# Gates as one more column of the row scratch, in place of gate sums on TensorE

**Trace summary.** How to read it: one execution, slowest core, us unless ns; L and a number is a source line. 1 busy time by engine, 2 the same in 40 slices (tenths; PEclk the granted TensorE clock), 3 DMA queues, 4 the chain that set the end, 5 groups by cost and what they waited for, 6 DMA issues and landing times.

```text
span 1054.4 us, 19374 instructions
## 1 busy us (share of the span) xinstructions
PE 1029.6 (98%) x5964; PEld 842.0 (80%) x5965; DVE 713.8 (68%) x762; ACT 539.0 (51%) x855; POOL 687.8 (65%) x500
## 2 busy tenths in 40 slices
PE   8899999999999999999999999999999999999996
PEld 7678777888888888888888888787888888888884
DVE  6999988878877887888778878675442524344221
ACT  2756675557655665566556766534342414334221
POOL 2799888887988898879887999525423334244111
PEclk9899999999999999999999999899999999999999
DMA  8612111111111111112110100735505243350100
GB/s 317 229 41 73 48 41 41 41 63 58 40 40 40 49 70 40 40 40 80 40 40 0 41 1 16 278 117 186 199 25 197 72 165 99 128 200 30 41 19 27
DMA packets 29818, 87.22 MB, mean 83 GB/s; under 512 B 4248, under 2 KB 4376, under 8 KB 27216
## 3 DMA queue, kind: packets, MB, share of 16 engines
q1 hardware_dynamic: 21152, 67.77, 18.2%
q0 software_dynamic: 4880, 12.59, 3.6%
q10 hardware_dynamic: 3744, 6.33, 1.6%
HBM read 76.19 MB, written 13.89 MB: 85 GB/s over the span
## 4 chain that ended last, share of the span: by engine, by line
PE 87%; DVE 4%; POOL 2%; ACT 2%; SPq 2%; issue 1%; DMA 1%; ACTq 0%; DVEq 0%; POOLq 0%
PE bank L577 22%; PE bank L601 15%; PE bank L769 14%; PE bank L747 14%; PE bank L605 7%; PE bank L756 2%; DVE work L1226 2%; PE bank L515 2%; PE bank L546 2%; PE bank L630 1%; PE bank L785 1%; PE bank L727 1%; DMA win_raw<-in_moe_w_in 1%; PE bank L542 1%; PE bank L554 1%
## 5 line engine op out<-in xcount | busy, mean ns | idle before, releaser
L1226 DVE RECIPROCAL work<-work 128x256 f32<-128x256 f32 x192 | 328.0, 1730 | 40.1 <-POOL work L1072 40.1
L1072 POOL TENSOR_TENSOR work<-work 128x512 f32<-128x512 f32 x96 | 144.0, 1500 | 59.2 <-ACT work L879 58.9
L601 PE MATMUL bank<-wout_hi,g_hi 128*128 128x512 f32 x384 | 156.1, 406 | 0.0
L1122 POOL DMA_INDIRECT out<-e_y_sb,slot_token x29 | 30.5, 1052 | 185.5 <-ACT e_y_sb L998 174.2
L601 PE MATMUL bank<-wout_lo,g_hi 128*128 128x512 f32 x384 | 151.0, 393 | 0.0
L1077 POOL TENSOR_TENSOR work<-work 128x512 f32<-128x512 f32 x96 | 135.0, 1406 | 8.8 <-ACT work L887 7.7
L894 ACT CAST g_hi<-work 128x512 fp32r<-128x512 f32 x96 | 59.9, 624 | 151.3 <-DVE work L1236 151.3
L1080 POOL TENSOR_TENSOR work<-work 128x512 f32<-128x512 f32 x96 | 132.0, 1375 | 7.5
L1084 POOL TENSOR_TENSOR g_lo<-work,g_hi 128x512 fp32r<-128x512 f32 x96 | 124.8, 1300 | 16.9 <-ACT g_hi L894 16.9
L1398 DVE TENSOR_TENSOR h_lo<-bank,h_hi 128x512 fp32r<-128x512 f32 x58 | 37.3, 685 | 119.7 <-ACT h_hi L982 119.7
L747 PE MATMUL bank<-w_parts,x_hi 128*128 x432 | 114.3, 396 | 0.3 <-DVE x_lo L1391 0.3
(11 more groups left out here) (181 smaller groups left out, 1731.8 us busy)
## 6 DMA issues: line engine op xcount, KB each, us to landing
raw<-in_moe_w SPq DMA_DIRECT2D x16, 2048.0 KB, 8.8
att<-in_heads SPq DMA_DIRECT2D x20, 1024.0 KB, 4.8
x_scratch<-tile_rows ACTq DMA_DIRECT2D x24, 256.0 KB, 2.3
win_raw<-in_moe_w_in SPq DMA_DIRECT2D x8, 512.0 KB, 13.6
wout_raw<-in_moe_w_out SPq DMA_DIRECT2D x8, 512.0 KB, 15.7
first_att<-in_heads SPq DMA_DIRECT2D x6, 512.0 KB, 9.1
att<-in_heads SPq DMA_DIRECT2D x2, 512.0 KB, 5.4
rows<-x_scratch,slot_token POOLq DMA_INDIRECT x32, 3.4
```

Of the source, the lines that this page charges most:

```text
L601: nc.tensor.matmul(acc[c][:], g_hi[:, f % 2, c * P:(c + 1) * P], wt[:, f, :], start=(f == 0 and n == 0), stop=False)
L1072: nc.gpsimd.tensor_tensor(h_den[:, s], h_den[:, s], h_q2[:, s], ALU.add).then_inc(den_ready, 1)
L1226: nc.vector.reciprocal(den, den).then_inc(recip_done, 1)
```

**Starting point.**

- three runs: 1053.69, 1054.8, 1055.24 us
- profiled execution: 1056.17 us; its span 1054.4 us
- TensorE (PE) busy: 1029.6 us, 98% of the span
- VectorE (DVE) busy: 713.8 us, 68%
- GpSimd (POOL) busy: 687.8 us, 65%
- ScalarE (ACT) busy: 539.0 us, 51%
- PE in the chain that ended last: 87%
- mean granted TensorE clock: 0.989

**Task.**

```python
x = attention(q, k, v)                    # 3072 tokens x 512
h = x @ w_in                              # 512 -> 2048
x = rational(h) @ w_out                   # -> 512

logits = x @ w_gate + modality_bias[modality_id]
e_idx = np.argmax(logits, axis=1)
probs = np.exp(logits - logits.max(-1, keepdims=True))
probs /= probs.sum(-1, keepdims=True) + 1e-09
gate_w = probs[np.arange(N), e_idx]       # = 1 / sum of exp, one number per token
for e in range(8):
    mask = e_idx == e
    h = np.maximum(x[mask] @ w1[e], 0.0)  # 512 -> 1024
    out[mask] = gate_w[mask, None] * (h @ w2[e])
```

**Patch.** The scratch gets a 513th column. ScalarE stores the gate of every token there by a DMA of 24 single elements per partition. Before that, in the dense stage, it stores the modality values there, so that the early gathers read a column that has been written. Each gather brings the gate along in its row of 513, and ScalarE copies it from there into `slot_gate` ahead of the copy of the block's transposed rows; the early blocks keep their own gates. `sum_gates`, its operands, and the wait for its result go. The gathers from block 2 on wait for the gate store, and the later ones for the copy of the gate out of the buffer that they overwrite, where they waited for the transposes. VectorE works the gates out earlier. Its low part of the second early block's rows now waits for the row stores.

```diff
-    x2_dram = nc.dram_tensor("x2_scratch", [N, DM], F32, kind="Internal").ap()
+    x2_dram = nc.dram_tensor("x2_scratch", [N, DM + 1], F32, kind="Internal").ap()
...
-        rows = sb("rows", [P, 2, DM], F32, late)
+        rows = sb("rows", [P, 2, DM + 1], F32, late)
@@ TensorE
-            def sum_gates(half):
-                pe.wait_ge(gates_laid, half + 1)
-                for t in range(half * TILES // 2, (half + 1) * TILES // 2):
-                    m = nc.tensor.matmul(bank_a[1][:, 64:128], r_in_slot[:, t, :], r_gates[:, t].rearrange("p a b -> p (a b)"),
-                                         start=(t == 0), stop=(t == TILES - 1))
-                if half == 1:
-                    m.then_inc(gates_summed, 1)
...
             early_down(1, lambda: transpose_rows(2, 0, 2))
-            sum_gates(0)
-            sum_gates(1)
             pe.wait_ge(table_ready, 1)
@@ ScalarE
-                    act.dma_start(x2_dram[bass.ds(at(g, GC, c) * P, P), :], tile_rows[:, c]).then_inc(x2_stored, 16)
+                    act.dma_start(x2_dram[bass.ds(at(g, GC, c) * P, P), 0:DM], tile_rows[:, c]).then_inc(x2_stored, 16)
...
             group(0, first=True)
+            act.wait_ge(bias_step, 2)
+            act.dma_start(x2_dram.rearrange("(t p) w -> p t w", p=P)[:, :, DM:DM + 1], modality_f[:].unsqueeze(2),
+                          allow_slow_non_contiguous=True).then_inc(gates_stored, 16)
...
-            def high_rows(j):
+            def high_rows(j, s=None):
                 act.wait_ge(e_xT, opened(j + 1))
+                if s is not None:
+                    nc.scalar.copy(slot_gate[:, bass.ds(j, 1)], rows[:, s, DM:DM + 1]).then_inc(gate_copied, 1)
                 nc.scalar.copy(x_hi[:], bank_xT[:].rearrange("d (k t) -> d k t", k=KT)).then_inc(e_x_hi, 1)
...
             early_relu(1, 1)
+            act.wait_ge(gate_worked, 1)
+            act.dma_start(x2_dram.rearrange("(t p) w -> p t w", p=P)[:, :, DM:DM + 1], r_gate[:].unsqueeze(2), allow_slow_non_contiguous=True).then_inc(gates_stored, 16)
             split_high(act, 1, 1, 1)
...
-            high_rows(2)
+            high_rows(2, 0)
             gate_out(1, 1, None)
-            act.wait_ge(gates_ready, 1)
             split_high(act, 2, 1, 1)
             act.wait_ge(table_ready, 1)
             act.wait_ge(e_h, opened(6))
-            high_rows(3)
+            high_rows(3, 1)
@@ GpSimd
             pool.wait_ge(x2_stored, opened(16 * TILES))
+            pool.wait_ge(gates_stored, 32)
             pool.wait_ge(e_xT, opened(1))
             gather(2)
...
             pool.wait_ge(table_ready, 1)
-            pool.wait_ge(e_xT, opened(3))
+            pool.wait_ge(gate_copied, opened(1))
             gather(4)
...
                 if j + 3 <= BLOCKS:
-                    pool.wait_ge(e_xT, opened(j + 2))
+                    pool.wait_ge(gate_copied, opened(j + 2 - EARLY))
                     gather(j + 3)
@@ VectorE
             dve.wait_ge(e_x_hi, opened(2))
+            dve.wait_ge(x2_stored, opened(16 * TILES))
...
+            dve.wait_ge(exp_ready, 1)
+            rest = slice(TILES - GC, TILES)
+            done(nc.vector.tensor_reduce(r_gate[:, rest], r_exp[:, rest], AX_X, ALU.add))
+            done(nc.vector.tensor_scalar(r_gate[:, rest], r_gate[:, rest], 1e-9, None, ALU.add))
+            nc.vector.reciprocal(r_gate[:, rest], r_gate[:, rest]).then_inc(gate_worked, 1)
             split_low(dve, 2, 0, 0, (1, 2, 3))
...
             low_hidden(1)
-            for i in range(2):
-                ts = slice(i * TILES // 2, (i + 1) * TILES // 2)
-                nc.vector.tensor_tensor(r_gates[:, ts], r_in_block[:, ts].unsqueeze(2).to_broadcast([P, TILES // 2, 2, 32]),
-                                        r_values[:, ts].unsqueeze(3).to_broadcast([P, TILES // 2, 2, 32]),
-                                        ALU.mult).then_inc(gates_laid, 1)
```

More of the change, by code:

```diff
@@ L241, in rational_moe_kernel @@
         exp_ready = sem("exp_ready")
+        gate_worked = sem("gate_worked")
+        gates_stored = sem("gates_stored")
+        gate_copied = loop_sem("gate_copied")
         running_ready = sem("running_ready")
@@ L996, in gate_out @@
                 if visit is not None:
+                    act.wait_ge(gate_copied, opened(j + 1 - EARLY))
                     act.wait_ge(e_out[s], 16 * visit)
@@ L1004, in block_step @@
                 if not (isinstance(j, int) and j == BLOCKS - 1):
-                    high_rows(j + 2)
+                    high_rows(j + 2, s)
                 next_weights(2, j)
@@ L1112, in group @@
                         pool.wait_ge(early_tokens, 1)
+                        pool.wait_ge(gates_stored, 16)
                         pool.wait_ge(x2_stored, opened(16 * (TILES - GC)))
@@ L1427, in _ @@
             split_low(dve, 2, 0, 0, (0,))
+            dve.wait_ge(early_exp, 1)
+            early = slice(0, TILES - GC)
+            done(nc.vector.tensor_reduce(r_gate[:, early], r_exp[:, early], AX_X, ALU.add))
+            done(nc.vector.tensor_scalar(r_gate[:, early], r_gate[:, early], 1e-9, None, ALU.add))
+            done(nc.vector.reciprocal(r_gate[:, early], r_gate[:, early]))
+            done(nc.vector.tensor_tensor(q_gates[:], q_taken[:], r_gate[:, early].unsqueeze(1).to_broadcast([P, EARLY, TILES - GC]),
+                                         ALU.mult))
+            nc.vector.tensor_reduce(slot_gate[:, 0:EARLY], q_gates[:], AX_X, ALU.add).then_inc(early_gates, 1)
             dve.wait_ge(counts_ready, 1)
@@ L1459, in _ @@
                     low_hidden(0)
[L1461 to L1478, removed]
             dve.wait_ge(slots_summed, 1)
@@ L1516, in _ @@
             low_rows(2)
-            dve.wait_ge(gates_summed, 1)
-            done(nc.vector.tensor_copy(slot_gate[:, EARLY:], bank_a[1][:, 64:96]))
-            nc.vector.tensor_tensor(slot_gate[:, EARLY:], slot_gate[:, EARLY:], bank_a[1][:, 96:128], ALU.add).then_inc(gates_ready, 1)
             relu(2)
```

**After the run.** The kernel now needs 1.7% more time.

The changed kernel takes 1072.14 us, median of four runs (1071.2 to 1074.81), beside 1054.24 us for the kernel before in the same session: 1.0169 times as long, 95% interval 1.0148 to 1.0191. The profiled execution has a span of 1070.2 us, where the one before had 1054.4, so the two traces differ by 15.8 us and not by 17.9: the profiled execution of the kernel before took 1056.17 us, more than any of the four measured ones.

A forecast was written before the change was run, and what follows sets the result against it. TensorE was taken to bound the kernel, also between the dense layers and the expert blocks. Gate matmuls -2.6, late store +0.7, wider gathers and gate copy +0.3 sum to -1.6, so about 1053.2 us; range 1051.7 to 1058.0 us.

The forecast's parts named there:

- The gate matmuls stand in the chain and 2.6 us come off: Behind the second early block: the 24 gate matmuls, 2.60 us in TensorE's chain, go, if nothing else gets longer.
- The gather has no slack, and the store has 9.4 us to land: Block 2's gather, before issued at 701.78 us, now waits for the gate store, issued at about 692.4.
- The store lands at 702.5 us, 707 at the latest: Late gate store ahead of block 2's gather: landing between 700 and 707 us, likeliest 702.5, which is 0.7 us late.
- The 18 ns: Late gate store: time per small packet on ScalarE's queue; 192 per engine would be an estimated 3.4 us.
- the strongest way to the other side: Late gate store: 4-byte elements cost some 50 ns, landing near 707 us, 5 us of TensorE standing, 1057.5 us in all.
- The early store has plenty of time: Dense stage: the early column store, of the modality values, has plenty of time; no cost was put on it.
- Later blocks have slack: Blocks after block 3: slack for the wider row gathers and gate copies; no cost was put on them.
- The wider gathers and the gate copies add 0.3 us: Blocks 2 and 3: row gathers with one more column add 0.1 us, the gate copy ahead of block 3's copy 0.2.

**Why the prediction was wrong.**

The kernel got 17.9 us slower, 1.7%, where 1.6 us faster was forecast as the likeliest case and 3.2 us slower as the far end of the range.

**The main cause is the store of the gates as 3072 single elements, on the path of the first regular gather.** It took 18.7 us, the gather of block 2 was issued at 715.48 us in place of 701.78, and TensorE stood 10.39 us ahead of the block's transposes in place of 0.67. With the same 12 KB stored as 128 contiguous rows in a scratch of their own (which nothing reads, so the blocks were scaled by the wrong column), and everything else of the change in place, the store landed in 5.8 us, the gather followed the tokens by 1 us, and the kernel took 1062.03 us: 1.0056 times the kernel before in place of 1.0169, so some 12 of the 17.9 us. In the traces the stand is 10.39 of these, and 2.4 more are TensorE's clock behind it: the granted clock fell to 0.50, its 1.2 GHz level, while TensorE stood idle, and what followed up to about 724 us ran at it (the eight matmuls behind the transposes took 3.41 us in place of 1.85). Against them stand 1.6 us that the contiguous kernel lost in the sixteen matmuls ahead of the transposes, at a granted clock of 0.62 to 0.69.

**Step by step.**

- *The gate matmuls stand in the chain and 2.6 us come off.* Right, as far as they go: they are gone, and between the transposes of block 2 and its up-projection the trace has 4.50 us in place of 5.08, in spite of the lower clock. With both column stores out of the way the gain in that stretch was 1.9 us, as TensorE then stood 0.70 us ahead of the up-projection.
- *The gather has no slack, and the store has 9.4 us to land.* Right, and this is where the time went.
- *The store lands at 702.5 us, 707 at the latest.* This is the step that failed. The issue was forecast at 692.4 us and came at 695.80, about as much later as the tokens; what was wrong is the time from issue to landing, 10.1 us in the forecast and 18.7 measured. The forecast had three terms in it: the weight load in the way until 698 us, then 3.4 us for the packets at 18 ns each, then 2 to 3 us to land. In the trace the store's first packets come at 700 us, 4.2 us behind the issue, beside a weight load that was issued 4.6 us later than before and whose packets go on until about 705 (it landed in 15.7 us, beside the contiguous store in 9.0); the packets go on until about 709.5; and some 5 us without any packet follow, until 714.5. The 18 ns came from 288 packets in the first 20 us, which load small tables into the on-chip memory; here writes of 4 bytes go to the chip's memory, at 44 ns each by the records. But no run bears out a price per packet: a store of half of the elements landed in 14.7 us with 12 ns each, and a whole one with 23 ns each had the gather 22.0 us behind its issue, later than the 19.7 here. The sentence on the strongest way to the other side named this mechanism, with 50 ns. It sized the stand at 5 us and had no term for the clock and too little for the tail, so the range ended at 1058.
- *The early store has plenty of time.* Its own landing has. But its 3088 packets go out on ScalarE's queue just ahead of the stores of four tiles of rows, and ScalarE, which issues them, was held 3.82 us in one issue in place of 1.56. TensorE stood 3.45 us for a copy of ScalarE's in place of 1.20 and then ran at a lower clock, and that stage took 3.0 us longer than before. With that store issued some 60 us sooner the hold was 0.82 us, twelve matmuls there took 2.88 us in place of 5.01, and the dense stage ended 5.6 us sooner, 1.8 us sooner than before; why it got shorter than before is not known. The kernel took 1068.73 us in place of 1072.14 (1.0133 and 1.0169 times the kernel before, with overlapping intervals). So this store cost some 3 us in a stage that the forecast called free.
- *Later blocks have slack.* In waiting, they have: no new wait shows there. But the two row buffers grew by 4 bytes each, so all that is allocated after them moved by 8 bytes, and the 24 matmuls of an up-projection take 5.60 us in place of 5.48. The forecast did not think of addresses. The kernel before, with 8 empty bytes per partition there and one more wait on VectorE that no engine stood for, has the same 5.60 us and took 1.0040 times as long (1.0024 to 1.0056), 4.2 us. Of its trace's 5.0 us, 2.4 come over the regular blocks, and 2.3 of the changed kernel's do; 1.6 of the 5.0 are a last down-projection at a granted clock of 0.77, which the changed kernel's trace does not have, and 0.8 lie in the dense stage. Padding the changed kernel to a move of 64 bytes left 5.63 us.
- *The wider gathers and the gate copies add 0.3 us.* No run speaks against it, and none shows it alone. In the kernel with contiguous gates TensorE did not stand for the rows of block 2 at all, with the sixteen matmuls ahead slowed by 1.6 us, and waited 0.4 us ahead of block 3's up-projection, where it had been 0.3.

With the contiguous gates, the earlier first store and the padding together the kernel took 1.0020 times the one before, 2.3 us more in place of 17.9. Up to its last down-projection its trace is 2.4 us behind the one before: 0.7 us by the transposes of block 2, less 1.9 us saved between them and block 2's up-projection, then 0.4 us up to the first down-projection and 3.2 us, the slower up-projections, over the blocks. So the net of the idea without the slower up-projections would be a gain of about 1 us, which is an estimate from that run (2.3 - 3.2).

**What the Trainium skill says of it.** "DMA: Bandwidth & Descriptors", section "Rules for kernel authors", states that a last dimension that isn't contiguous becomes one descriptor per element; the trace agrees, with 3088 packets for 3072 elements. The same page, in "Anatomy of one DMA — SWDGE (gpsimd) path", says of a DMA issued from GpSimd that the semaphore can't be signalled before the last byte is confirmed in the target memory, and that this "can cause a surprisingly long delay especially when the write target is HBM". The trace agrees in kind: this store was issued from ScalarE, and after its last packets in the records, at about 709.5 us, it took until 714.5 (issue at 695.80 and 18.7 us). The page gives about 2 us for the whole fixed part of its path; here the measured tail is over twice that, and the measurement decides.

**What stays open.** Why the up-projection is slower is not settled. Its stationary operands (`x_hi`, `x_lo`) moved by 8 bytes, and its streamed operand (`w1_parts`), allocated ahead of the row buffers, did not; in the down-projection both operands moved by the same amount, and it stayed at 5.48 to 5.50 us. That points to the distance between the two operands. A kernel in which both operands of the up-projection move was not run. Nor is it known what the 5 us at the end of a store by elements consist of, or why its packets take 12, 23 or 44 ns each in different kernels. The early column store, issued with no weight load beside it, took 18.9 us as well, but row stores were issued behind it on the same queue; a store by elements with nothing beside it has no landing time on record.

**What to carry to other kernels.**

Work on the bounding engine that is replaced by a DMA must be priced with that DMA's time to landing, and by the number of pieces that it is cut into, not by bytes: 12 KB in single elements took 18.7 us, in 128 rows 5.8 us. A busy time per packet, taken from another place of the trace, does not give that time. Ask of each such store both who waits for it and what is issued behind it on the same queue. When a buffer in the middle of an allocation grows by a few bytes, compare the durations of the matmuls that use what lies behind it, before looking for a wait.

**What was not expected of the hardware.**

- Moving the stationary operand of a matmul, and all that lies behind it, by 8 or by 64 bytes per partition, while its streamed operand stays, made 24 matmuls of 512 columns take 5.60 and 5.63 us in place of 5.48.
- The stores of rows (256 KB in 128 rows a store) landed in a median of 4.6 us with a row pitch of 2052 bytes, and in 2.3 us with 2048. The kernel before with the shift alone kept 2.3 us, the one with contiguous gates and 513 columns had 4.7. In the changed kernel VectorE waited 2.6 us and ScalarE 3.5 us for the last of them, which the chain of waits did not show; with the first column store issued earlier, the chain went through that landing.
- A store of 1536 elements took 14.7 us and one of 3072 took 18.7 us: leaving half of the elements out did not save half of the time.
- The 2 MB weight load beside the store by elements landed in 15.7 us, beside the contiguous store in 9.0 us.
- The granted clock also fell where TensorE had not stood. Right behind the 24 matmuls that sum the tokens, sixteen matmuls took 5.33 to 5.37 us in four of the eight traces and 3.76 or 3.77 in the other four. The last down-projection, ahead of which TensorE stands some 2 us in every trace, took 7.35 to 7.40 us at a granted clock of 0.77 in five traces and 5.76 at 1.00 in three.
